# Transposes of c moved into the w2 stage of a three-layer kernel on one core

## The diff under test

`slots_back(0)` and all six `c_back` on TensorE go into the second half's loop over f, the first of them ahead of its wait for the weights. ScalarE and VectorE take their evictions in the new order, and ScalarE makes two of its first four splits of w_out behind G's high part instead of before it. No instruction's shape or count is changed.

```diff
# TensorE (slots_back and c_back are now defined ahead of the loop, as they were)
             for g in range(2):
                 if g:
+                    c_back(0)
                     pe.wait_ge(w2b_ld, 16 * 3)
                     pe.wait_ge(w2c_ld, 16 * 2)
                 for f in range(8):
...
                     for j in range(4):
                         mm = pe.matmul(ps[32 * j:32 * j + 32, g, 0:DM], hT[:, 8 * g + f, 32 * j:32 * j + 32], w2_tile((4 * g + j) * 8 + f),
                                        start=(f == 0), stop=(f == 7), tile_position=(0, 32 * j))
+                    if g and f == 0:
+                        slots_back(0)
+                    if g and 1 <= f < 6:
+                        c_back(f)
                 mm.then_inc(so_mm, 1)
-            slots_back(0)
-            c_back(0)
-            c_back(1)
             slots_back(1)
...
-            for m in range(2, 6):
-                c_back(m)
# ScalarE
-            for g in range(2):
-                act.wait_ge(so_mm, g + 1)
-                nc.scalar.copy(so_sb[:, g, :], ps[:, g, 0:DM]).then_inc(so_evac, 1)
-            act.wait_ge(so_mm, 2)
...
-            c_back(0)
+            act.wait_ge(so_mm, 1)
+            nc.scalar.copy(so_sb[:, 0, :], ps[:, 0, 0:DM]).then_inc(so_evac, 1)
+            for m in (0, 2, 4):
+                c_back(m)
+            act.wait_ge(so_mm, 2)
+            nc.scalar.copy(so_sb[:, 1, :], ps[:, 1, 0:DM]).then_inc(so_evac, 1)
             act.wait_ge(cst_done, 6)
-            for f in range(4):
+            for f in range(2):
                 w_part(f)
             act.wait_ge(gq_mm, 1)
             nc.scalar.copy(Gq_hi[:], ps[:, 0, :]).then_inc(gq_hi, 1)
-            c_back(2)
-            c_back(4)
+            for f in range(2, 4):
+                w_part(f)
# VectorE (the loop that picks the slots into sC is now slots_in(g))
-            c_back(1)
-            dve.wait_ge(so_mm, 2)
+            dve.wait_ge(so_mm, 1)
+            slots_in(0)
+            for m in (1, 3, 5):
+                c_back(m)
+            slots_in(1)
             w_rest(0)
             w_rest(1)
             dve.wait_ge(gq_hi, 1)
             nc.vector.tensor_tensor(Gq_lo[:], ps[:, 0, :], Gq_hi[:].bitcast(F32), ALU.subtract).then_inc(gq_lo, 1)
-            c_back(3)
-            c_back(5)
```

More of the change, by code:

```diff
@@ L578, in _ @@
                 mm.then_inc(hT_mm, 1)
-            pe.wait_ge(w2a_ld, 16 * 5)
-            for g in range(2):
[L582 to L591, removed]
             def slots_back(g):
@@ L607, in c_back @@
                 mm.then_inc(cT_mm, 1)
-            slots_back(0)
-            c_back(0)
-            c_back(1)
+            pe.wait_ge(w2a_ld, 16 * 5)
+            for g in range(2):
+                if g:
+                    c_back(0)
+                    pe.wait_ge(w2b_ld, 16 * 3)
+                    pe.wait_ge(w2c_ld, 16 * 2)
+                for f in range(8):
+                    if f % 4 == 0:
+                        pe.wait_ge(hT_evac, 2 * g + f // 4 + 1)
+                    for j in range(4):
+                        mm = pe.matmul(ps[32 * j:32 * j + 32, g, 0:DM], hT[:, 8 * g + f, 32 * j:32 * j + 32], w2_tile((4 * g + j) * 8 + f),
+                                       start=(f == 0), stop=(f == 7), tile_position=(0, 32 * j))
+                    if g and f == 0:
+                        slots_back(0)
+                    if g and 1 <= f < 6:
+                        c_back(f)
+                mm.then_inc(so_mm, 1)
             slots_back(1)
@@ L1103, in _, with slots_in @@
                 nc.vector.tensor_tensor(cst[:, :, a + 1, :], C_sb[:], chf, ALU.subtract).then_inc(cst_done, 1)
-            for g in range(2):
+            def slots_in(g):
                 dve.wait_ge(soT_mm, g + 1)
```

## The program it belongs to

```python
def reference(q, k, v, alpha, phi, w1, w2, w_in, w_out):
    x = attention(q, k, v, alpha)                 # (3072, 384)
    logits = x @ phi                              # (3072, 32)
    d = softmax(logits, over tokens)
    c = softmax(logits, over slots)               # (3072, 32)
    slot_input = d.T @ x                          # 8 experts x 4 slots x 384
    slot_out[e] = relu(slot_input[e] @ w1[e]) @ w2[e]      # 32 x 384
    x = c @ slot_out                              # (3072, 384)
    h = x @ w_in                                  # (3072, 2048)
    g = where(h > 0, h, exp(min(h, 0)) - 1)
    return g @ w_out                              # (3072, 384)
```

## The kernel as it stood

| quantity | value |
|---|---|
| median of three runs | 578.9 us (572.55 to 579.53) |
| the profiled execution's own time | 576.91 us |
| its span in the trace | 574.7 us |
| TensorE busy | 517.0 us, 90% of the span |
| VectorE busy | 410.8 us, 71% |
| ScalarE busy | 227.8 us, 40% |
| mean granted TensorE clock | 0.834 of full |

### Its profile

One profiled execution on the slowest core, in us unless ns is written; L12 is line 12 of the kernel. 1 busy time (PEld: TensorE's weight loads), 2 busy tenths in 40 slices (PEclk: granted clock), 3 DMA queues, 4 the chain that ended last, 5 costly groups with the idle time before them and its releaser, 6 DMA issues.

```text
span 574.7 us, 21752 instructions
## 1 busy us (share of the span) xinstructions
PE 517.0 (90%) x9380; PEld 470.4 (82%) x9380; DVE 410.8 (71%) x703; ACT 227.8 (40%) x445; POOL 48.9 (9%) x98
## 2 busy tenths in 40 slices
PE   2698998989989999997869879999999999999996
PEld 2688887878978888886733349999999999999996
DVE  6778787767778777775454359977787687777773
ACT  1123333332333333323631256654454554544541
POOL 1202222210222221010000000000000000000000
PEclk9999997555555555555799998999999999999999
DMA  5424444452334545330699960010010010100101
GB/s 135 119 73 107 113 123 124 122 121 69 92 91 120 122 124 111 87 109 17 231 376 373 399 241 2 1 45 12 1 55 0 0 55 0 56 0 0 55 1 55
DMA packets 50051, 56.54 MB, mean 98 GB/s; under 512 B 28336, under 2 KB 41904, under 8 KB 49584
## 3 DMA queue, kind: packets, MB, share of 16 engines
q1 hardware_dynamic: 49968, 55.29, 32.2%
HBM read 50.56 MB, written 4.72 MB: 96 GB/s over the span
## 4 chain that ended last, share of the span: by engine, by line
PE 77%; issue 13%; DVE 4%; DMA 4%; ACT 1%; SPq 0%; POOLq 0%; DVEq 0%; POOL 0%; ACTq 0%
PE ps L357 23%; PE ps L644 12%; PE ps L645 12%; PE ps L646 12%; PE ps L627 4%; PE ps L413 4%; PE ps L443 3%; DMA wo_sb<-in_moe_w_out 3%; PE ps L424 3%; PE ps L457 2%; PE ps L568 2%; DVE sc L881 2%; PE ps L552 1%; DVE Q L861 1%; DMA kr<-in_k 1%
## 5 line engine op out<-in xcount | busy, mean ns | idle before, releaser
L357 PE MATMUL ps<-Q,K 48*64 48x32 f32 (+1 forms) x3840 | 112.3, 279 | 22.4 <-DVE Q L861 11.2
L644 PE MATMUL ps<-whi,ghi 128*128 128x384 f32 x384 | 129.7, 338 | 2.2 <-DVE glo L1157 2.2
L357 PEld LDWEIGHTS ps<-Q,K 48*64 48x64 f32 (+1 forms) x3840 | 103.5, 204 | 32.3 <-DVE K L861 16.2
L645 PE MATMUL ps<-wlo,ghi 128*128 128x384 f32 x384 | 129.7, 338 | 0.0
L646 PE MATMUL ps<-whi,glo 128*128 128x384 f32 x384 | 129.1, 336 | 0.0
L881 DVE COPY_PREDICATED sc<-mask_sb,ps 128x384 f32<-128x384 int32 x96 | 75.8, 791 | 45.2 <-PE ps L357 38.0
L818 ACT ACTIVATE e_sb<-ps 128x512 f32<-128x512 f32 x96 | 57.5, 600 | 90.2 <-PE ps L627 90.2
L644 PEld LDWEIGHTS ps<-whi,ghi 128*128 128x128 f32 x384 | 72.5, 189 | 3.6 <-issue 3.4
L645 PEld LDWEIGHTS ps<-wlo,ghi 128*128 128x128 f32 x384 | 72.5, 189 | 3.6
L646 PEld LDWEIGHTS ps<-whi,glo 128*128 128x128 f32 x384 | 72.6, 189 | 0.0
L1145 DVE SCALAR_TENSOR_TENSOR g_sb<-ps,e_sb 128x512 f32<-128x512 f32 x96 | 66.4, 692 | 3.3
(11 more groups left out here) (114 smaller groups left out, 556.9 us busy)
## 6 DMA issues: line engine op xcount, KB each, us to landing
w1a<-in_moe_w SPq DMA_DIRECT2D x16, 512.0 KB, 4.9
al<-in_alpha SPq DMA_DIRECT2D x32, 144.0 KB, 3.3
qr<-in_q SPq DMA_DIRECT2D x32, 144.0 KB, 3.6
kr<-in_k SPq DMA_DIRECT2D x32, 144.0 KB, 3.2
v_sb<-in_v SPq DMA_DIRECT2D x64, 72.0 KB, 2.8
w2a<-in_moe_w SPq DMA_DIRECT2D x4, 1152.0 KB, 12.9
w2b<-in_moe_w SPq DMA_DIRECT2D x3, 1536.0 KB, 16.6
out_y<-o_sb SPq DMA_DIRECT2D x6, 768.0 KB, 3.5
```

Of the source, the lines that this page charges most:

```text
L357: mm = pe.matmul(ps[p * C:p * C + m, bank + h, slot * RW + cp * HALF:slot * RW + cp * HALF + HALF], keys[h * HB:h * HB + D, c * C:c * C + ...
L644: pe.matmul(ps[:, a, 0:DM], g_h, whi[:, f, :], start=(f == 0), stop=False)
L645: pe.matmul(ps[:, a, 0:DM], g_h, wlo[:, f, :], start=False, stop=False)
```

## Timing with the edit

Run time went up by 0.76%.

The changed kernel took 580.71 us (median of 15 runs, 576.89 to 586.67), the kernel before, in the same comparison, 576.39 us (15 runs, 572.55 to 582.55). The ratio is 1.0076 with a 95% interval of 1.0044 to 1.0109: a small loss, about 4.3 us.

A forecast was written before the change was run, and what follows sets the result against it. About 15 of 575 us were touched, bound by TensorE waiting for weights, then for a chain through three engines. Costs in front and gains behind summed to +0.5 us, give or take 1.5; forecast 578.8 us, range 573.0 to 582.5.

The forecast's parts named there:

- the same four terms: Second w2 half to G's spreading: chunk 0 free, 23 transposes about 3.0 us, less two shorter paths; sum +0.5 us.
- The first chunk becomes free.: Ahead of the second w2 half: transposes of c's first chunk fit into 0.94 us of idleness behind the w2b load.
- 23 transposes cost about 3.0 us.: Inside the second w2 half: 3 slot and 20 c transposes slip the slots' copy from 331.48 to about 334.5 us.
- may cost something each time: Changes between narrow and full matmuls on TensorE: a possible cost, given as reason for the give or take of 1.5 us.
- What comes back behind: Slots' copy to G's product 1.7 instead of 2.2 us; spreading starts at about 340.3 instead of 339.83 us.
- The danger named: Start of feed-forward blocks: TensorE's new gap lengthens its clock's dip over seven tiles, about 592 us; over 2% slower, chance 0.03.
- Not measurable.: Whole kernel: +0.5 us, give or take 1.5, against runs from 572.55 to 579.53 us; within 2%, chance 0.95.

The follow-up runs named there:

- first copy: The kernel before run again with no edit, as a kernel of its own: 580.82 us (10 runs), ratio 1.0059 (1.0018 to 1.0101).
- second copy: The kernel before run again with no edit, in five rounds ahead of the changed one: 580.49 us (12 runs), ratio 0.9999 (0.9968 to 1.0030).

## Afterwards

### Why the prediction was wrong

**Main cause.** The change moved transposes that had cost TensorE little, because it was waiting for ScalarE and VectorE to make G's two parts, into a stretch where TensorE itself sets the pace, and broke that stretch up. With no weights waited for on either side, the stage from the first transpose of hT (the experts' hidden values, which the w2 stage reads) to the first feed-forward matmul took 26.6 us before and 30.0 us after: +3.4 us, in two pairs of traces. Its parts: the second w2 half 5.3 to 9.6 us (+4.3), chunk 0 ahead of it +0.7, the path from that half to G's product −0.5, from there to the spreading −1.0. With five of the six chunks taken out of the half again, the stage took 27.5 us. In whole times, with the same weight load left out of both kernels so that neither would wait, the mean spans of 12 executions each lay 4.0 us apart, give or take 1.3. Of the measured 4.3 us (ratio 1.0076, interval 1.0044 to 1.0109) the 3.4 us are what the runs place in the stage, for executions without waits.

**The step that failed: a baseline with waits, and a price left out.** The prediction summed to +0.5 us: nothing for chunk 0, which was to fit into the wait for w2b; +3.0 us for the 23 other transposes; −0.5 us from the copy of the slots to G's product; −2.0 us from there to the spreading, mainly because ScalarE's high part of G no longer stands behind weight splits that had waited for wo. Against the kernel before without waits the same four terms measured +0.7, +4.3, −0.5 and −1.0 us. So of the 2.9 us between +0.5 and +3.4, about 1.7 us are waits that the prediction took for the kernel's own (0.94 us for w2b, and behind it those for wi and wo), and 1.3 us are the transposes, priced too low.

Those waits are not in every execution. Two traces of the kernel before have them (28.7 and 28.9 us for the stage), a third has not (26.6 us). Where the stretch from the start of token mixing to hT took 17.1 us, TensorE waited for w2b; where it took 18.4 us or more, it did not. How late the stage begins does not decide it: a variant of the changed kernel reached hT at 320.8 us without that wait, a copy of the kernel before at 321.0 us with it. Leaving out 1.5 MB of w2's load brought the kernel before from 580.52 to 578.03 us (ratio 0.9934, 0.9897 to 0.9971), and the changed one without it took 583.39 us in the same comparison. That fits a kernel before that can use earlier weights and a changed one that cannot, but it is not shown: the changed kernel with the load was not timed beside them.

**"The first chunk becomes free."** Only beside the wait for w2b. In the one trace with both, of a variant that moved chunk 0 but not the others, the second half began 9.01 us behind hT, against 8.94 and 9.10 in the waiting traces of the kernel before. In every trace without that wait the chunk cost 0.7 us (8.52 instead of 7.83 us to the second half).

**"23 transposes cost about 3.0 us."** They cost 4.3 us. The prediction named the change between narrow and full-width matmuls as something that "may cost something each time" but gave it no term. It is about 0.29 us for each stay, six stays in all, besides 0.11 us for each transpose (6 x 0.29 + 23 x 0.11 = 4.3): with two stays fewer and the same transposes the half took 9.0 instead of 9.6 us.

**What comes back behind.** From the copy of the slots to G's product 1.7 us were predicted and 1.57 measured (345.38 to 346.95), from there to the spreading 4.1 and 4.31. The mechanism was right, and the sizes too; what was wrong is what they were set against, 6.12 us where an execution without waits has 5.29.

**The clock.** The danger named was a longer dip of TensorE's clock at the start of the feed-forward blocks. In three traces of the changed kernel there was none (227.3 us from the first feed-forward matmul to the end, against 228.9 and 228.8 in the two waiting traces of the kernel before, whose clock showed 0.91 in 340 to 360 us). But the kernel before without waits had no dip either (227.4), and the changed kernel without part of w2's load had one (228.9), so this is not the change's doing as far as the runs show.

**"Not measurable."** Fifteen runs on each side gave an interval of 0.65%, and the change lies outside it. That 580.71 us still lies in the forecast range of 573.0 to 582.5 is no merit of the sum, since that range takes in the whole scatter of the kernel before. On the other hand, one unchanged copy of the kernel before measured 1.0059 (1.0018 to 1.0101) and another 0.9999, so an interval that leaves out 1 by a little is not yet a cause.

**What stays open.** Three comparisons gave 1.0076, 1.0032 and 1.0073 for the change. Executions of the kernel before that wait lose only 1.2 to 1.3 us in the stage by the change (28.7 and 28.9 to 30.0 us), and the two traced ones had the clock's dip behind it besides: from hT to the end they took 257.6 and 257.7 us, the changed kernel 257.3. So from hT on the change costs about nothing against an execution that waits, and 3.3 us against one that does not (254.0 us); in the pair of traces without part of w2's load it was 4.9 us (254.0 and 258.9), because there only the changed kernel had the dip. How many executions wait and how many have the dip is not known, and so it was not settled whether the stage and the dip make up the whole 4.3 us. What is left would lie ahead of the stage. It may be scatter (hT began anywhere between 317.1 and 329.6 us in the traces of one and the same program). It may also belong to the changed program: in all five traces of kernels with c among the narrow matmuls, token mixing's first 40 matmuls took 4.8 to 6.3 us, while three of the six other traces have 3.43 us. No run tests this.

### What to carry to other kernels

Before work is moved into a wait, ask in how many executions that wait is there: a wait for a load is gone when the stages between the load's start and its use run slower (17.1 us with the wait, 18.4 us and more without), and the moved work then stands on the path. Work that already runs in the shade of another engine's chain is cheap where it is; 16 transposes cost 1.0 us there, and 20 of the same cost 3.6 us (five times 1.37 − 0.65) between narrow matmuls. If full-width transposes must go among narrow matmuls, put them in few, long groups.

### What the runs showed of the hardware

TensorE's clock took different ways through the same attention loops, which kept it 87 to 90% busy. From 100 to 280 us the granted clock was 0.50 (the lower of its two levels, 1.2 of 2.4 GHz) in the first trace of the kernel before and 0.56 in its first copy, but 1.00 in the second copy; 1.00, 0.52 and 1.00 in three traces of the changed kernel; and 0.83 in a variant, which went from 1.00 down to 0.50 on the way. Full speed did not make attention shorter (the mixing of tokens began at 300.0 and 304.0 us at the lower level, at 309.3 at the higher one, all in the kernel before).

Behind attention TensorE waited 2.6 us for the softmax in every trace, and there the ways parted again. In all five traces that came through attention at full clock the clock then fell, and line 552's first 40 matmuls took 5.1 to 6.3 us. Of the five that came at or near the lower level, three took 3.43 us and two 4.80 and 4.82 us. What decides between them is not shown.
